# 32 unused bytes in front of the large tiles of an attention, expert and MLP kernel

## The edit

One tile of 32 bytes in each partition is allocated and never used. What is allocated after it (`a_parts`, `pp_hi`, `pp_lo`, `gw_both`, `gw_high`, the buffers of attention, `g_parts`, the second set of weight buffers, `h_hi`, `h_lo`, `mlp_f`) lies 32 bytes further on. What is allocated before it (`ident`, `ones`, `acc`, the stages, the first set of weight buffers, the gate's tiles) stays where it was. No instruction is added or taken away.

```diff
         wg_hi = sb("wg_hi", [P, KT, E], F32R)
         wg_lo = sb("wg_lo", [P, KT, E], F32R)
         s_and_b = sb("s_and_b", [P, 2])
+        sb("to_64_bytes", [P, 8])
 
         a_parts = sb("a_parts", [P, 2 * QUADS * N], F32R)
```

## What the kernel has to compute

```python
def _attn_ref(q, k, v, p):                 # q, k, v: (4, 8, 576, 64), p: (4, 8, 32, 64)
    p_packed = sm_attn(p, k, v)            # softmax attention, scale 1/8
    return sm_attn(q, p_packed, p_packed)
...
def _moe_ref(x, w_gate, w1, w2):           # x: (2304, 512), E = 8, w1: (8, 512, 1024)
    P = np.exp(logits - logits.max())      # logits = x @ w_gate
    for _ in range(8):
        P /= P.sum(1, keepdims=True) + 1e-09
        P /= P.sum(0, keepdims=True) + 1e-09
        P *= N / E
    for e in range(E):
        out += P[:, e:e + 1] * (np.maximum(x @ w1[e], 0.0) @ w2[e])
...
def _moe2_ref(x, w_in, w_out, s, b):       # w_in: (512, 2048), w_out: (2048, 512)
    r = np.maximum(x @ w_in, 0.0)
    return (s * (r * r) + b) @ w_out
...
# the attention output, (2304, 512), goes through _moe_ref and then _moe2_ref
```

## Baseline

| | |
|---|---|
| time, median of 3 | 1855.65 us (1855.14 to 1855.69) |
| span of the profiled execution | 1852.9 us |
| TensorE matmul busy | 1820.4 us, 98% |
| TensorE weight load busy | 1600.1 us, 86% |
| VectorE busy | 1104.8 us, 60% |
| ScalarE busy | 474.3 us, 26% |
| GpSimd busy | 294.4 us, 16% |
| chain that ended last, by line | TensorE L981 92%, VectorE L868 1% |
| DMA | 61.57 MB, 33 GB/s over the span |

### One profiled run, no edit

The page is one execution under the profiler, slowest core; times in us unless marked ns, Lnnn a source line. Parts: engine busy times, 40 slices in busy tenths (PEclk is TensorE's granted clock), DMA queues, the critical chain, the costliest instruction groups (busy, mean ns, idle before and its releaser), DMA issues.

```text
span 1852.9 us, 27461 instructions
## 1 busy us (share of the span) xinstructions
PE 1820.4 (98%) x10426; PEld 1600.1 (86%) x10426; DVE 1104.8 (60%) x1792; ACT 474.3 (26%) x910; POOL 294.4 (16%) x197
## 2 busy tenths in 40 slices
PE   7989999999999999999999999999999999999999
PEld 5678888889888888988888898888888898888888
DVE  4667677666665666666566666656666545555445
ACT  4442222223222322322222232222223221122112
POOL 1231111112111111211111121111111011111100
PEclk9989999999999999999999999999999999999999
DMA  9511000001100000010000001000000000000002
GB/s 222 125 35 35 24 24 23 23 23 34 34 23 23 23 23 23 34 34 23 23 23 23 23 34 34 23 23 23 23 23 23 24 12 23 23 23 23 0 0 102
DMA packets 80259, 61.57 MB, mean 33 GB/s; under 512 B 43104, under 2 KB 67680, under 8 KB 80224
## 3 DMA queue, kind: packets, MB, share of 16 engines
q1 hardware_dynamic: 80224, 61.11, 11.7%
HBM read 56.38 MB, written 4.72 MB: 33 GB/s over the span
## 4 chain that ended last, share of the span: by engine, by line
PE 93%; DVE 4%; ACT 1%; issue 1%; SPq 1%; DMA 0%; DVEq 0%
PE PS L981 92%; DVE acc L868 1%; PE PS L995 0%; SPq L322 0%; DMA k_raw<-k_dram 0%; DVE a_parts L726 0%; PE PS L1217 0%; DVE stat L702 0%; ACT a_parts L448 0%; DVE g_parts L749 0%; DVE h_lo L956 0%; ACT mlp_f L621 0%; ACT second L448 0%; DVE second L703 0%; DVE stat L713 0%
## 5 line engine op out<-in xcount | busy, mean ns | idle before, releaser
L981 PE MATMUL PS<-w_hi,h_hi 128*128 128x512 f32 x1440 | 569.7, 396 | 8.8 <-DVE acc L868 6.3
L981 PE MATMUL PS<-w_lo,h_hi 128*128 128x512 f32 x1440 | 566.0, 393 | 0.0
L981 PE MATMUL PS<-w_hi,h_lo 128*128 128x512 f32 x1440 | 565.9, 393 | 0.0
L873 DVE SCALAR_TENSOR_TENSOR acc<-PS,gate,acc 128x512 f32<-128x512 f32 x522 | 392.0, 751 | 283.7 <-PE PS L981 282.2
L981 PE MATMUL PS<-a_parts,g_parts 128*128 128x288 f32 x3072 | 438.9, 295 | 0.0
L981 PEld LDWEIGHTS PS<-a_parts,g_parts 128*128 128x128 f32 x3072 | 420.2, 188 | 5.7 <-DVE h_lo L854 0.3
L589 ACT ACTIVATE h_hi<-PS 128x576 fp32r<-128x576 f32 x256 | 167.0, 652 | 957.9 <-PE PS L981 957.9
L981 PEld LDWEIGHTS PS<-w_hi,h_hi 128*128 128x128 f32 x1440 | 270.8, 188 | 76.2 <-DVE acc L868 11.1
L981 PEld LDWEIGHTS PS<-w_hi,h_lo 128*128 128x128 f32 x1440 | 270.7, 188 | 61.8
L981 PEld LDWEIGHTS PS<-w_lo,h_hi 128*128 128x128 f32 x1440 | 270.9, 188 | 55.8
L397 POOL CAST w_hi<-stage 128x1024 fp32r<-128x1024 f32 x80 | 83.4, 1042 | 1348.7 <-PE PS L981 1348.5
(11 more groups left out here) (126 smaller groups left out, 1086.1 us busy)
## 6 DMA issues: line engine op xcount, KB each, us to landing
stage<-moe_w_dram SPq DMA_DIRECT2D x64, 512.0 KB, 3.4
out_dram<-acc SPq DMA_DIRECT2D x18, 256.0 KB, 2.0
k_raw<-k_dram SPq DMA_DIRECT2D x16, 256.0 KB, 5.9
q_raw<-q_dram SPq DMA_DIRECT2D x16, 256.0 KB, 5.5
v_raw<-v_dram SPq DMA_DIRECT2D x4, 1024.0 KB, 6.1
stage<-moe_w_in_dram SPq DMA_DIRECT2D x8, 512.0 KB, 3.3
stage<-moe_w_out_dram SPq DMA_DIRECT2D x8, 512.0 KB, 3.3
k_tail<-k_dram SPq DMA_DIRECT2D x4, 128.0 KB, 4.9
```

The source lines that it names most:

```text
L873: return nc.vector.scalar_tensor_tensor(out=dst, in0=y, scalar=share, in1=dst, op0=ALU.mult, op1=ALU.add)
L981: return nc.tensor.matmul(dst, lhsT, rhs, start=start, stop=stop)
```

## Expected

TensorE was taken to set the end, busy 1,820.4 of 1,852.9 us. 20 even groups x 108 matmuls x 7.7 ns gave 16.6 us, cut to 15 us off 1855.65: about 1841 us, range 1835 to 1859.

## On the chip

New time over old: 0.998, so close to no change.

The kernel after takes 1851.01 us (1849.90 to 1852.12, 13 runs) against 1854.85 us (1854.08 to 1855.84, 13 runs) for the kernel before on the same chip: 3.8 us less, ratio 0.998 with a 95% interval of 0.9971 to 0.9988. It is faster, by 0.2%, and the forecast was 1841 us with a range from 1835 to 1859.

What follows compares the result with a forecast made beforehand.

Steps and rivals of the forecast that it cites:

- TensorE alone sets the end, and only its pace between matmuls can move the time: Whole kernel: TensorE busy 1,820.4 of 1,852.9 us; VectorE and the loads cause only 6.3 us of waits there.
- even groups are slow because of where their operands lie, moving against stationary: Output matmuls: 234.4 ns in even groups, 226.7 ns in odd; ending the 7.7 ns mismatch saves 16.6 us.
- groups that settle late: Even groups: some won't settle at once, so 15 us is taken off in place of 16.6 us.
- the mismatch is one of the place modulo 64, so that the change ends it: Even groups' output matmuls: moving at a multiple of 64, stationary 32 bytes beside; after the change all groups fast, 16.6 us less.
- the strongest way to the slow side: Output matmuls: a moving operand at a multiple of 64 is itself slow; odd groups add 16.6 us, 1872 us; slower, 0.2.
- the place's last bits may not matter: Even groups' output matmuls: the 234 ns belong to the buffer's region, so time stays; within 0.2%, chance 0.3.
- The hidden products were taken as unmoved: Hidden products, experts and MLP: about 133 ns in groups of both kinds, taken to stay so.

## Looking back

### Why the prediction was wrong

The main cause of the 3.8 us: the 32 bytes changed the distance in address between moving and stationary operand of the even groups' output products, from 160 to 128 bytes modulo 512. 53 steps of these matmuls then take 12.32 in place of 12.41 us, twice in each of 20 groups, which makes an estimated 3.7 us. About 1 us of that was lost in the stretches with packed products, attention's part came about 1 us sooner, and 0.3 us is one fast stretch of hidden products whose cause is open. It isn't the multiple of 64: with no large operand at one, but the distance at 128 bytes, the kernel took 1851.91 us, against 1854.57 for the kernel before beside it, and the even blocks 12.32 us, as after the change.

- **That TensorE alone sets the end, and only its pace between matmuls can move the time: right but for attention.** VectorE's and the weight loads' busy times are unchanged within 0.5 us, and the waits on VectorE's adds are 6.2 us after 6.3. These 6.3 us are part of the 8.8 us of idle time in that row of the profile, which the prediction took for all of it. But the first output matmul also came 1.07 us sooner, by what happened in attention.
- **That even groups are slow because of where their operands lie, moving against stationary: right, and near in size, in part by luck.** Even output matmuls came 234.4 ns apart, odd ones 226.7 ns, and the prediction put the difference, 7.7 ns, down to the operands' places. With every large tile at a multiple of 512, the even blocks took 12.04 us like the odd ones and the kernel 1840.01 us, 14.6 us less than the kernel before on that chip, 0.7 us of it ahead of the first output. The 7.7 ns came from 18 steps; whole blocks of 53 steps give 7.0 ns (234.2 against 227.1), which makes an estimated 15 us and not 16.6. The prediction took 1.6 us off for groups that settle late, with no row behind it, and the two errors cancel. With every one 480 bytes beyond such a multiple it took 1841.55 us. The forecast of 1841 us is what this placement gives, but not what the change does.
- **That the mismatch is one of the place modulo 64, so that the change ends it: wrong, and this is the step that failed.** The trace of before had only two cases, distance 0 and distance 160 modulo 512, and these differ modulo 64, 128, 256 and 512 alike. I took the smallest. The change leaves a distance of 128 bytes, nothing modulo 64, and 232.4 ns a matmul over 53 steps: 1.8 of the 7.0 ns came back, where all were forecast. The allocation could have told that the first pair lies at another multiple of 64 than the rest, if not what that costs.
- **That the strongest way to the slow side is a moving operand at a multiple of 64 by itself (1872 us): wrong.** With all large operands at multiples of 512 the output matmuls are as fast as the odd groups were before.
- **That the place's last bits may not matter, with the time unchanged, at 0.3: near in outcome, for another reason.** The time fell by 0.207%, only 0.13 us past the 0.2% where this case ends, so which side it fell on is luck. The last bits matter, both ways: with the hidden values alone moved by the 32 bytes, to a multiple of 64, the kernel took 1860.88 us, 6.3 us more, as the odd groups' distance went from 0 to 480 modulo 512 (32 bytes the other way) and their blocks from 12.04 to 12.36 us. Nor is it the region of the first pair: 384 bytes further on in the same region, with everything in line, its blocks were fast.
- **Terms that were missing.** Packed products read the first pair of `w1` as moving operand, at the same changed distance, and went the other way: they came 119.9 ns apart after the change and 117.7 before. Attention's buffers moved as well: in every kernel with `k_raw` at a multiple of 512 its loads landed in 4.9 to 5.0 us, in every other one, all 480 bytes beyond one, in 5.9 to 6.1 us. With the fast loads the first output matmul started 0.7 to 1.2 us sooner than in the kernel before; with the slow ones it started up to 0.5 us later than there. With attention's buffers alone moved the time was 1853.90 against 1854.62 us, within the measurement. The hidden products were taken as unmoved, and nearly were, but for the one stretch of 12.71 in place of 13.03 us.

The granted clock is no part of this: 0.997 and 0.996 in the mean, and 1.00 in the stretches of both paces in the kernel before. "Loading the next tile's weights doesn't steal SBUF read bandwidth from the running matmul", says the Trainium skill, TensorE: Matmul & The Clock Gate, section Step-by-step: what each phase is for. Going by that sentence one would have expected no difference by where the two operands lie, and an unchanged time. In this kernel weight loads are under way for 86% of the span beside the matmuls, and the 512-column matmul came 226.7 to 234.4 ns apart with nothing but placement to tell the two cases apart. For the forecast the measurement decides. No run here shows whether the load and the running matmul hinder each other's reads, or where.

What stays open: the rule that gives a cost to each distance. Two kernels with the distance 128 in even groups had blocks of 12.32 us, and the one with the hidden values alone moved had 12.36 us, with `w2` and `h` at the very addresses they have after the change. So something beside these two addresses has a say, and no run shows what. Only six distances were tried, and why packed products get slower where output products get faster isn't shown. Why the k loads land sooner isn't shown either. `k_raw` went from 480 bytes beyond a multiple of 512 to one, so it could be a matter of 64, 128, 256 or 512; `q_raw`, which went from 64 to 96 bytes beyond a multiple of 512, stayed at 5.5 and 5.6 us.

### What to carry to other kernels

Where TensorE runs without gaps, compare the start-to-start time of equal matmuls between double buffers. If it differs with the same shape and clock, look at the distance in address of moving from stationary operand, not at the alignment of each. Here pads that made it 0 modulo 512 were worth 14.6 us of 1854.62 (0.8%), for 544 bytes a partition. A difference seen between two buffers says that the place matters, not modulo what; before pricing a shift, write down the full addresses of both cases.

### What the runs showed of the hardware that wasn't expected

- The pace of 128x512 float32r matmuls, each with a weight load of 128x128, depends on the distance of moving from stationary operand. In 53 steps: 12.04 to 12.06 us at 0 and at 256 modulo 512, 12.13 us at 64, 12.32 to 12.36 us at 128, 12.36 us at 480, 12.41 us at 160. It isn't all: the same two addresses gave 12.32 us in one kernel and 12.36 us in another.
- The other shapes follow it differently. 128x256 products came 117.7 ns apart at 160, 119.1 ns at 0 and 119.9 ns at 128. The MLP's hidden products (96 of 128x288 between two blocks of outputs) took 13.01 to 13.04 us in most stretches, but 12.71 or 12.72 us in some, with their two operands at the same addresses.
- Loads of 256 KB whose destination moved by 32 bytes, to a multiple of 512, landed in 4.9 in place of 5.9 us. Other tiles of attention moved with it, so the cause is not shown apart.
